# Top-32 attention and routed experts: GpSimd's sums cut per tile, and the early rows turned into indices on GpSimd

## The diff under test

Three edits. (1) GpSimd's `sums` of one pass over three tiles (128x864) becomes three passes over one tile each (128x288): the first ahead of `subtract(0)`, the second behind `subtract(1)`, the third where the whole stood. (2) `smaller_halves` moves ahead of `subtract(1)`. (3) VectorE's four instructions of step (4, 1) are gone: GpSimd makes the indices in five small passes in `early_rows`, ahead of the gathers in `early_moves`, and ScalarE writes the gates straight from PSUM with a second small copy in `take_rows`; TensorE's wait for `early_row_gate` is gone and ScalarE's is on `early_rows_in`.

```diff
--- before.py
+++ after.py
@@ -188,7 +188,8 @@
 
         owner_sb = ranked[:, 2 * BLOCKS, 0:BLOCKS]
         rank_sb = ranked[:, BLOCKS:2 * BLOCKS, :]
-        rows_sb = ranked[:, 2 * BLOCKS + 1, :]
+        rows_sb = ranked[:, 2 * BLOCKS + 1, 0:TER]
+        used_sb = ranked[:, 2 * BLOCKS + 1, TER:2 * TER]
 
         def s_at(slot):
             return s_sb[:, slot * S:(slot + 1) * S]
@@ -291,9 +292,9 @@
         ranks_in = sem("ranks_in")
         early_rows_in = sem("early_rows_in")
         early_rows_ps = sem("early_rows_ps")
+        early_found = sem("early_found")
         early_row_in = sem("early_row_in")
         early_row_out = sem("early_row_out")
-        early_row_gate = sem("early_row_gate")
         ew1_in = sem("ew1_in")
         ew2_in = sem("ew2_in")
         exs_in = [sem(f"exs_in{a}") for a in range(2)]
@@ -571,8 +572,6 @@
                 pe.wait_ge(exs_in[par], 16 * (t // 2 + 1))
                 if t > 0:
                     pe.wait_ge(ehT_done, 2 * t)
-                if t % TER == 0:
-                    pe.wait_ge(early_row_gate, t // TER + 1)
                 for c in range(DC):
                     mm = pe.transpose(ps[:, 7, c * P:(c + 1) * P], xs_sb[:, par, c * P:(c + 1) * P], id_sb[:, :])
                 mm.then_inc(exT_ps, 1)
@@ -877,7 +876,8 @@
 
             def take_rows(b):
                 act.wait_ge(early_rows_ps, b + 1)
-                act.activation(rows_sb, ps[:, 3, 0:E], ACT.Copy).then_inc(early_rows_in, 1)
+                act.activation(early_gate[:, b * TER:(b + 1) * TER], ps[:, 3, TER:2 * TER], ACT.Copy)
+                act.activation(rows_sb, ps[:, 3, 0:TER], ACT.Copy).then_inc(early_rows_in, 1)
 
             def normalise(r, k, routes=lambda: None):
 
@@ -917,7 +917,7 @@
                     act.activation(hT_sb[:, 4:8, :].rearrange(flat), ps[:, 7, :], ACT.Copy).then_inc(ehT_done, 1)
                 elif c == CHUNKS - 1:
                     if t % TER == 0:
-                        act.wait_ge(early_row_gate, t // TER + 1)
+                        act.wait_ge(early_rows_in, t // TER + 1)
                     if t > 1:
                         act.wait_ge(ey_out[t % 2], 16 * (t // 2))
                     act.wait_ge(ey_ps, t + 1)
@@ -1328,15 +1328,6 @@
                         step(dve.tensor_reduce(left_f[:, :], own[:, 0:COLS - BLOCKS, :].rearrange("p c e -> p e c"),
                                                AX.X, ALU.add))
                         dve.tensor_copy(left[:, :], left_f[:, :]).then_inc(left_ready, 1)
-                elif (k, rnd) == (4, 1):
-                    t = slice(b * TER, (b + 1) * TER)
-                    rows = rows_sb
-                    dve.wait_ge(early_rows_in, b + 1)
-                    step(dve.tensor_scalar(early_f[:, t], rows[:, 0:TER], float(SKIP), None, ALU.add))
-                    dve.scalar_tensor_tensor(out=early_in[:, t], in0=early_f[:, t], scalar=float(SKIP),
-                                             in1=early_f[:, t], op0=ALU.is_lt, op1=ALU.mult).then_inc(early_row_in, 1)
-                    dve.tensor_copy(early_out[:, t], early_f[:, t]).then_inc(early_row_out, 1)
-                    dve.tensor_copy(early_gate[:, t], rows[:, TER:2 * TER]).then_inc(early_row_gate, 1)
 
             largest(0, True)
             dve.wait_ge(consts_in, 64)
@@ -1474,6 +1465,18 @@
                 pool.tensor_tensor(lg_all[:, at:at + GROUP * GW], lg_all[:, at:at + GROUP * GW],
                                    part[:, k % 2, :], ALU.add).then_inc(lg_added, 1)
 
+            def early_rows(b):
+                t = slice(b * TER, (b + 1) * TER)
+                pool.wait_ge(early_rows_in, b + 1)
+                pool.tensor_scalar(early_f[:, t], rows_sb, float(SKIP), None, ALU.add).then_inc(early_found, 1)
+                pool.wait_ge(early_found, 3 * b + 1)
+                pool.tensor_scalar(used_sb, early_f[:, t], float(SKIP), None, ALU.is_lt).then_inc(early_found, 1)
+                pool.tensor_copy(early_out[:, t], early_f[:, t]).then_inc(early_row_out, 1)
+                pool.wait_ge(early_found, 3 * b + 2)
+                pool.tensor_tensor(early_f[:, t], early_f[:, t], used_sb, ALU.mult).then_inc(early_found, 1)
+                pool.wait_ge(early_found, 3 * b + 3)
+                pool.tensor_copy(early_in[:, t], early_f[:, t]).then_inc(early_row_in, 1)
+
             def early_gather(t):
                 if t > 1:
                     pool.wait_ge(exT_ps, t - 1)
@@ -1490,6 +1493,7 @@
             def early_moves(q):
                 for b in range(ROUNDS_E):
                     if q == 2 * GROUPS * b + FROM - 1:
+                        early_rows(b)
                         pool.wait_ge(early_row_in, b + 1)
                         pool.wait_ge(x_out, 16 * 3 * (b + 1))
                         early_gather(TER * b)
@@ -1501,16 +1505,16 @@
                     if t < LAST and q == early_step[(CHUNKS - 1, t)] + 1:
                         early_scatter(t)
 
-            def sums(g):
-
-                a, b = (x.bitcast(I32) for x in halves_at(g))
-                hold(pool, evac, BIAS + GROUP * (g + 1))
-                pool.tensor_tensor(pair[:, 2 + g % 2, :, :].bitcast(I32), a, b, ALU.add).then_inc(summed, 1)
+            def sums(g, j):
+
+                a, b = (x[:, j, :].bitcast(I32) for x in halves_at(g))
+                hold(pool, evac, BIAS + GROUP * g + j + 1)
+                pool.tensor_tensor(pair[:, 2 + g % 2, j, :].bitcast(I32), a, b, ALU.add).then_inc(summed, 1)
 
             def smaller_halves(g):
 
                 larger, smaller = (pair[:, at, :, :].bitcast(I32) for at in (0, 2 + g % 2))
-                hold(pool, summed, g + 1)
+                hold(pool, summed, GROUP * (g + 1))
                 hold(pool, upper_done, GROUP * (g + 1))
                 pool.tensor_tensor(smaller, smaller, larger, ALU.subtract).then_inc(lower_done, 1)
 
@@ -1545,14 +1549,20 @@
                     edges(GROUP - final)
                     if k > 0 or not first:
                         guard_sums(*before(r, k, 1))
+                    more = GROUPS * r + k + 2 < TILES // GROUP
+                    if more:
+                        sums(GROUPS * r + k + 2, 0)
                     subtract(0)
-                    subtract(1)
                     if not final:
                         smaller_halves(GROUPS * r + k + 1)
+                    subtract(1)
+                    if more:
+                        sums(GROUPS * r + k + 2, 1)
+                    if not final:
                         subtract(2)
                     early_moves(GROUPS * (r - 2) + k)
-                    if GROUPS * r + k + 2 < TILES // GROUP:
-                        sums(GROUPS * r + k + 2)
+                    if more:
+                        sums(GROUPS * r + k + 2, 2)
                     if k < GROUPS - 1:
                         biases(r, k + 1)
                     elif not last:
@@ -1560,10 +1570,12 @@
                     if not final and (k > 0 or not first):
                         add_logits(*before(r, k, 1))
 
-            sums(0)
+            for j in range(GROUP):
+                sums(0, j)
             smaller_halves(0)
             biases(0, 0)
-            sums(1)
+            for j in range(GROUP):
+                sums(1, j)
             for r in range(UNITS // 2):
                 mask(r, r == 0, r == UNITS // 2 - 1)
             guard_sums(UNITS // 2 - 1, GROUPS - 1)
```

## The program it belongs to

```python
# q, k, v: (4, 8, 576, 64) float32; moe_w_gate (512, 8), moe_w_local (512, 1), w1 (8, 512, 1024), w2 (8, 1024, 512)
scores = q @ k.transpose(0, 1, 3, 2) / np.sqrt(64)
kth = np.partition(scores, -32, axis=-1)[..., -32:-31]          # the 32nd largest of each row of 576
scores = np.where(scores >= kth, scores, -1e9)
attn = softmax(scores)
x = (attn @ v).transpose(0, 2, 1, 3).reshape(4, 576, 512)
logits = x @ w_gate
local_gate = sigmoid(x @ w_local)
for b in range(4):
    prev_e = -1
    for s in range(576):
        fresh = argmax(logits[b, s])
        e = fresh if s == 0 or local_gate[b, s] < 0.5 else prev_e
        prev_e = e
        p = softmax(logits[b, s])
        out[b, s] = p[e] * (np.maximum(x[b, s] @ w1[e], 0) @ w2[e])
```

## Baseline

| | before |
|---|---|
| device time, median of 3 (lowest to highest) | 916.6 us (916.04 to 919.87) |
| the profiled execution, its time / its span | 917.19 / 915.3 us |
| DVE busy in the span | 707.3 us (77%) |
| PE busy | 758.8 us (83%) |
| POOL busy | 519.6 us (57%) |
| ACT busy | 513.0 us (56%) |
| L1089 MAX8, DVE, 864 times | 338.8 us busy, 447 ns each |
| L1092 MATCH_REPLACE8, DVE, 576 times | 249.2 us busy, 442 ns each |
| L1541 `subtract`, POOL, 128x576, 143 times | 1416 ns each |
| L1508 `sums`, POOL, 128x864, 48 times | 2159 ns each; idle before them 32.1 us, most of it until ACT L828 |
| L1515 `smaller_halves`, POOL, 128x864, 48 times | 2090 ns each |
| L1536 `edges`, POOL, 128x3, 48 times | 228 ns each |
| DVE idle before L1089 | 16.4 us, 15.9 of it until POOL L1515 |

### Its profile

The page is one execution under the profiler, slowest core; times in us unless marked ns, Lnnn a source line. Parts: engine busy times, 40 slices in busy tenths (PEclk is TensorE's granted clock), DMA queues, the critical chain, the costliest instruction groups (busy, mean ns, idle before and its releaser), DMA issues.

```text
span 915.3 us, 17305 instructions
## 1 busy us (share of the span) xinstructions
PE 758.8 (83%) x4434; PEld 402.7 (44%) x4435; DVE 707.3 (77%) x2393; ACT 513.0 (56%) x1089; POOL 519.6 (57%) x554
## 2 busy tenths in 40 slices
PE   3675767766699989896999998789988799999995
PEld 1343544444354544453444444334444344444442
DVE  6999999999999999999999999988984621010100
ACT  2767677756488777665777776557676211111110
POOL 2766777675668777675876866566765111111110
PEclk7679688787599999988999998989999899999998
DMA  3091101030137565665667676628669644755810
GB/s 131 8 408 46 54 1 54 3 104 15 63 142 294 210 242 214 270 251 204 237 223 303 235 278 255 243 78 322 254 250 360 268 161 171 276 211 216 342 61 25
DMA packets 23466, 171.21 MB, mean 187 GB/s; under 512 B 5259, under 2 KB 6539, under 8 KB 15184
## 3 DMA queue, kind: packets, MB, share of 16 engines
q10 hardware_dynamic: 6624, 96.47, 26.8%
q1 hardware_dynamic: 12912, 62.43, 18.2%
q0 software_dynamic: 3840, 11.28, 3.6%
HBM read 160.73 MB, written 10.75 MB: 187 GB/s over the span
## 4 chain that ended last, share of the span: by engine, by line
PE 37%; DVE 27%; issue 22%; ACT 8%; POOL 2%; DMA 1%; ACTq 1%; DVEq 0%; POOLq 0%
DVE top L1089 14%; DVE pair L1092 9%; PE ps L754 8%; PE ps L759 8%; PE ps L595 4%; PE ps L604 4%; PE ps L456 4%; PE ps L485 3%; ACT p_sb L836 2%; ACT p_sb L843 2%; PE ps L446 2%; ACT pT_sb L851 1%; PE ps L744 1%; DVE pair L1103 1%; PE ps L588 1%
## 5 line engine op out<-in xcount | busy, mean ns | idle before, releaser
L1089 DVE MAX8 top<-pair 128x8 f32<-128x288 f32 x864 | 338.8, 447 | 16.4 <-POOL pair L1515 15.9
L1092 DVE MATCH_REPLACE8 pair<-top,pair 128x288 f32<-128x288 f32 x576 | 249.2, 442 | 0.0
L1541 POOL TENSOR_TENSOR p_sb<-s_sb,p_sb 128x576 f32<-128x576 f32 x143 | 200.3, 1416 | 56.1 <-ACT p_sb L836 56.1
L456 PE MATMUL ps<-id_sb,p_sb 128*128 128x128 f32 x720 | 121.2, 305 | 95.0 <-ACT p_sb L843 94.7
L851 ACT ACTIVATE pT_sb<-ps 128x640 f32<-128x640 f32 x144 | 101.5, 705 | 111.8 <-PE ps L456 110.0
L456 PEld LDWEIGHTS ps<-id_sb,p_sb 128*128 128x128 f32 x720 | 87.6, 156 | 158.6 <-issue 158.3
L836 ACT ACTIVATE p_sb<-s_sb,edge 128x576 f32<-128x576 f32 x143 | 100.3, 765 | 72.5 <-POOL edge L1536 72.4
L446 PE MATMUL ps<-qk_sb 64*128 64x288 f32 (+1 forms) x640 | 120.6, 497 | 6.0 <-DMA qk_sb<-in_qk 4.2
L1422 DVE TENSOR_SCALAR moe<-ps 128x512 f32<-128x512 f32 x22 | 15.2, 692 | 138.6 <-PE ps L754 138.6
L1508 POOL TENSOR_TENSOR pair<-s_sb 128x864 int32<-128x864 int32 x48 | 103.6, 2159 | 32.1 <-ACT s_sb L828 29.4
L485 PE MATMUL ps<-pT_sb,v_sb 128*64 128x64 f32 (+5 forms) x1152 | 104.3, 335 | 12.0 <-ACT pT_sb L851 12.0
(11 more groups left out here) (155 smaller groups left out, 808.4 us busy)
## 6 DMA issues: line engine op xcount, KB each, us to landing
w_sb<-in_w ACTq DMA_DIRECT2D x46, 2048.0 KB, 10.8
w_sb<-in_w SPq DMA_DIRECT2D x18, 2048.0 KB, 11.4
qk_sb<-in_qk SPq DMA_DIRECT2D x15, 864.0 KB, 4.7
v_sb<-in_v SPq DMA_DIRECT2D x16, 320.0 KB, 4.6
x_dram<-w_sb SPq DMA_DIRECT2D x3, 1024.0 KB, 15.0
qk_sb<-in_qk SPq DMA_DIRECT2D x2, 432.0 KB, 3.7
x_dram<-w_sb SPq DMA_DIRECT2D x1, 768.0 KB, 14.3
x_dram<-w_sb SPq DMA_DIRECT2D x6, 64.0 KB, 14.9
```

What stands on the lines that cost most here:

```text
L456: mm = pe.transpose(ps[:, bank + c // 4, (c % 4) * P:(c % 4 + 1) * P], p_at(n % GROUP)[:, c * P:(c + 1) * P], id_sb[:, :])
L1089: dve.max(top_at(g, j, low, rnd), half_at(g, j, low, rnd)).then_inc(chain, 1)
L1092: dve.match_replace(half_at(g, j, low, rnd + 1), top_at(g, j, low, rnd), half_at(g, j, low, rnd), NEG).then_inc(chain, 1)
L1541: pool.tensor_tensor(p_at(j)[:, 0:S], s_at((GROUP * k + j) % RING), p_at(j)[:, 0:S], ALU.subtract).then_inc(added, 1)
```

## On the chip

Run time stayed within half a per cent, down by 0.45%.

| | before | changed |
|---|---|---|
| device time, median | 917.35 us (16 runs, 913.9 to 921.84) | 912.53 us (16 runs, 911.64 to 916.74) |
| ratio of the two | | 0.9955, 95% interval 0.9941 to 0.997 |
| span of the profiled execution | 915.3 us | 913.1 us |
| DVE / ACT / POOL busy | 707.3 / 513.0 / 519.6 us | 690.1 / 515.5 / 544.0 us |
| last threshold of the attention (L1117) starts at | 701.76 us | 695.65 us |

A forecast was written before the change was run, and what follows sets the result against it. VectorE was taken to bound the attention up to about 600 us, TensorE after it. 10 + 2.5 + 1.5 - 2 made about 12 us saved: 904.5 us forecast, range 897 to 914 us.

The forecast's parts named there:

- 12.5 were counted for it: Index instructions off VectorE, three batches: 10 us, plus 2.5 us (counted as 2 to 3) from the third batch's 5 us.
- the 15 us of the forecast: Four tiny VectorE instructions per batch: 5.3 us in the second batch, about 15 us over three, not all of it arriving.
- What VectorE no longer does comes off the time nearly one for one.: Attention up to about 600 us: VectorE, busy 77.5 of 80 us from 400 to 480 us, sets the time.
- GpSimd has 20 us to spare in 80, so five more passes are free.: GpSimd, per batch: five passes of about 0.23 us, plus 96 more starts of sums, cost nothing.
- The later exponentials, minus 2 us.: Each group: second and third exponentials start 1 to 2 us later, costing only where TensorE is the limit; minus 2 us.
- The named worst case: Smaller halves ahead of `subtract(1)` stall TensorE some 0.4 us in each of 40 groups; gain returned, 918 us.
- The earlier smaller halves, 1 to 2 us.: VectorE's wait for the smaller halves, 7.3 us in four places, is cut in part: 1 to 2 us saved.

## Afterwards

### Why the size of the forecast was wrong

**Main cause.** The change gained 4 us (917.35 to 912.53 us, ratio 0.9955) where 12 were forecast. Taking the index instructions off VectorE is worth 8 us by itself (908.57 us alone, ratio 0.9915), where 12.5 were counted for it. Half of the 8 us is given back by the edit beside it, which moved the smaller halves ahead of the second subtraction: with that one step put back and all else left, the kernel took 907.91 us (ratio 0.9921 of before). The other 4 us that were expected never came. In the groups with the gathers GpSimd makes the edge (the form of the threshold that ScalarE's mask needs) 2.0 to 3.5 us late once VectorE is relieved. There TensorE has expert work in front of the next scores, and VectorE runs out of scores. The loss of the 4 us is measured; that these late edges make it was read from the traces.

**What was right.** VectorE bounds the attention, and its four tiny instructions cost 5 us per batch. With them gone, the threshold of their group came 4.7, 5.4 and 5.2 us earlier against the group ahead of it in the three batches, which is the 15 us of the forecast. The direction was right too.

**"What VectorE no longer does comes off the time nearly one for one."** This step failed. Of the 5.4 and 5.2 us of batches two and three, 4.9 and 4.0 us were lost in the next group, where VectorE waited 4.76 and 4.26 us ahead of its pass over the larger halves (L1103) for scores that it had never waited for by more than 0.7 us. The bound moved within one group: before, GpSimd was done with its share at 413.3 us and stood for 4.80 us until the threshold; afterwards the threshold stood for 3.3 us until GpSimd.

The first batch kept its gain, although its edge was 2.0 us late as well. Two things differ there: TensorE did not wait for the gather, and its first eight expert matmuls, which stand ahead of the scores, ran at the higher of the clock's two levels. They took 1.94 us there and 3.68 us in the other two batches of the changed kernel (3.68, 3.50 and 3.57 us in the three of the kernel before):

```profile
246.03 1.94 PE L594 MATMUL ps<-w_sb,moe 128*64 128x512 f32 x8 [2.28 <-ACT moe L934]
...
core 0: us, PE busy (x) PEld busy (x) DVE busy (x) ACT busy (x) POOL busy (x), PEclk, DMA share, GB/s
246.10:247.90 1.80, 1.80 (x8) 0.48 (x9) 1.80 (x6) 0.00 (x0) 1.80 (x2) 1.00 0.03 9
417.70:421.20 3.50, 3.50 (x8) 0.73 (x8) 2.17 (x8) 0.00 (x0) 3.05 (x3) 0.50 0.49 207
```

Part of what the first batch kept was the luck of the clock: in the trace of the whole change with the weight loads held back these matmuls took 3.42 us in the first batch too, and with an edge just as late VectorE waited 1.82 us instead of 0.34.

**"GpSimd has 20 us to spare in 80, so five more passes are free."** This step failed, and by the traces it is the one behind the remaining shortfall. It read an average over six groups. The spare time lay in waits for the threshold, the very waits that a faster VectorE removes, and the group with the index passes also holds two gathers. The five passes and the pause behind them put 1.85 us between GpSimd's last subtraction and the first gather, where 0.18 us stood before. From 399.0 to 411.5 us GpSimd is busy 11.05 of 12.5 us, the rest being small gaps between its own instructions:

```profile
core 0: us, PE busy (x) PEld busy (x) DVE busy (x) ACT busy (x) POOL busy (x), PEclk, DMA share, GB/s
399.00:411.50 12.50, 11.08 (x87) 5.42 (x85) 12.50 (x45) 7.88 (x20) 11.05 (x17) 1.00 0.62 208
```

With the smaller halves in their old place, the indices on GpSimd and the gather in time, VectorE still waited 2.23 and 1.90 us in these groups, with the edge 2.5 and 2.3 us late. From threshold to the next L1103 it took 2.78 and 2.16 us longer than before, of which 2.04 and 1.83 lie ahead of the edge. The late edge costs only together with the expert work in front of the scores: with the transposes of the gathered rows and the first expert part one slot later, edges 2.1 and 2.4 us late made no wait (that kernel took 920.53 us, because the work crowded the later slot). No run took GpSimd's work away from these groups.

**The later exponentials, minus 2 us.** The forecast named the mechanism, but held that it costs only where TensorE is the limit and priced it at 2 us in all. It costs where VectorE is the limit as well, through what GpSimd does behind the subtractions. The whole change against the one with the smaller halves put back: the group after the second and third gather takes 18.2 and 17.4 us instead of 16.2 and 16.1. Around the second and third routing VectorE waits 1.4 instead of 0.5 us for the logits, and its scan takes 2.41 instead of 1.80 us beside a GpSimd pass. In other groups the new place gains a little, and at the last threshold the loss is 3.3 us (6.1 against 9.4 us ahead of the kernel before). TensorE's transposes of the group before it come late too (0.15 us ahead of that threshold instead of 1.68), and the attention's last matmuls with v start 8.1 us behind it instead of 6.6, which makes the loss 4.8 us (703.78 against 698.96; 708.73 before). The named worst case, every group slower by 0.4 us, did not come: ahead of the first routing the groups keep their 12.98 us.

**The earlier smaller halves, 1 to 2 us.** VectorE's wait for them over the whole kernel went from 15.9 to 13.8 us, as sized; with the index instructions left on VectorE, both first edits together gave 918.53 us against 916.43 us, a ratio of 1.0018 with an interval that holds 1. A gain not in the forecast came from the split: VectorE's pass over the larger halves had taken up to 3.29 us where 1.04 is its median, and at most 1.57 after, 7.2 us of VectorE's time in all. It was paid back in the waits for scores, which grew from 2.5 to 9.7 us with the index instructions left in place, and to 15.8 us in the whole change.

**The gather and the weight loads, not in the forecast.** The faster VectorE releases the reciprocals, ScalarE's last expert copy and the two 2 MB weight loads behind it 4.2 us earlier (410.65 to 406.49 us), while the gather behind five index passes comes forward by only 1.6 us. Before, the gather went out 2.6 us ahead of the loads; now they start together, and TensorE waits 5.03 and 4.44 us. With the loads held back until the rows were copied, the whole change took 909.29 us (ratio 0.9916), 3 us less. The same edit gave nothing beside the index instructions moved alone, with the sums and the smaller halves as before (908.63 against 908.57 us). So the late gather costs time only together with the moved smaller halves: either one undone brings the 3 to 4 us back. They are two links of one chain, and not two costs to be added.

The Trainium skill, in "DMA: Bandwidth & Descriptors" (Queues, rings and completion order), says that each DMA engine goes round the queue rows that have work, packet by packet. By that rule a gather on one row shares the engines with large loads on another. The traces agree in direction: the first gathers of the second and third batch landed in 5.3 and 5.6 us before, in 10.3 and 9.7 us with the loads beside them and in 3.5 and 3.6 us with the loads held back.

Still open: whether holding the loads back helps the kernel whose smaller halves alone were put back, and what an edge made ahead of the gathers would give. Neither was tried.

### What to carry to other kernels

An engine's spare time has to be read in the group where the work lands and behind the event that it waits for: idle time until the bottleneck's result vanishes as soon as the bottleneck gets faster. When a bottleneck is relieved, list what its earlier results release (here two 2 MB loads) and what must win the race against it (here a gather that got more work ahead of it). And time the parts of a combined change alone and with one part left out: here one reordered line, harmless in most groups, took back half the gain of the rest.

### What the runs showed of the hardware

- The same arithmetic on 128x4 took VectorE 1.94 us (L1336) and 1.38 us (L1339) beside long GpSimd passes, and GpSimd 0.19 to 0.23 us per pass. The two VectorE passes ended at 406.55 and 407.92, within 0.03 us of the GpSimd passes beside them. VectorE's pass over the larger halves (L1103), which reads two inputs, lasted through the GpSimd work that ran beside it and for its own time on top. Before, VectorE and GpSimd:

```profile
295.71 3.29 DVE L1103 TENSOR_TENSOR pair<-s_sb 128x864 f32<-128x864 f32 x1
...
295.01 1.00 POOL L1480 DMA_INDIRECT moe<-x_dram,early_in  x1 [0.30 <-issue]
296.04 2.03 POOL L1508 TENSOR_TENSOR pair<-s_sb 128x864 int32<-128x864 int32 x1
```

  L1103 ends at 299.00, about 1 us behind the end of the GpSimd pass at 298.07. The Trainium skill, in "SBUF — State Buffer" (SBUF: two separate sides), calls the port pair that both engines share an exclusive lock for a whole instruction, taken also by a VectorE instruction with two SBUF inputs against a GpSimd one that reads SBUF. These rows agree, and with the GpSimd pass split into three of 0.85 us the longest L1103 took 1.57 us.
- The clock moves one group of a single trace by 1.5 us. Of two kernels that are the same up to there (the whole change, without and with the weight loads held back), one ran the first eight expert matmuls of the first batch in 1.94 us and the other in 3.42 us, with the granted clock at 1.00 and 0.65 from 244 to 248 us (2.4 and 1.2 GHz are its levels); the group took 13.43 us in the one and 14.91 us in the other. In both, TensorE had stood idle for 2.2 to 2.3 us ahead of these matmuls.
- A gather of 128 rows on GpSimd's queue landed in 3.5 to 3.6 us with no large load started beside it, and in 9.7 to 10.3 us when two 2 MB loads on ScalarE's queue started with it (medians of two gathers each).
